# First group's layer in float32 from unsplit weights, with later down projections and moved units of attention

**Trace summary.** One profiled execution on the slowest core, in us unless ns is written; L12 is line 12 of the kernel. 1 busy time (PEld: TensorE's weight loads), 2 busy tenths in 40 slices (PEclk: granted clock), 3 DMA queues, 4 the chain that ended last, 5 costly groups with the idle time before them and its releaser, 6 DMA issues.

```text
span 903.7 us, 19330 instructions
## 1 busy us (share of the span) xinstructions
PE 880.4 (97%) x7890; PEld 731.4 (81%) x7890; DVE 516.4 (57%) x917; ACT 454.0 (50%) x859; POOL 69.5 (8%) x63
## 2 busy tenths in 40 slices
PE   7798899999999999999999999999999999999997
PEld 4787898888888888888888888888888888888885
DVE  6878975566555556633355655555454555454543
ACT  5876676666566666654677532332332232323222
POOL 3112211111111111100000100000000000000000
PEclk9999999999999999999999999999999999999999
DMA  8711223113111311500222200200200200200001
GB/s 280 221 59 48 86 78 114 44 34 89 45 45 63 101 45 33 183 3 1 71 88 88 70 1 1 70 1 0 70 1 1 70 1 0 71 1 1 35 1 38
DMA packets 22318, 50.86 MB, mean 56 GB/s; under 512 B 2384, under 2 KB 3152, under 8 KB 22224
## 3 DMA queue, kind: packets, MB, share of 16 engines
q1 hardware_dynamic: 22224, 49.55, 17.3%
HBM read 40.11 MB, written 9.44 MB: 55 GB/s over the span
## 4 chain that ended last, share of the span: by engine, by line
PE 90%; DVE 3%; DMA 2%; issue 2%; ACT 1%; POOL 1%; SPq 0%; DVEq 0%; ACTq 0%
PE h_ps L531 15%; PE h_ps L532 14%; PE h_ps L533 14%; PE y_ps L531 14%; PE y_ps L532 14%; PE y_ps L533 14%; PE att_ps L656 2%; PE att_ps L667 1%; DMA w_raw<-w 1%; DMA qkf_sb<-qkf 1%; PE att_ps L641 1%; PE att_ps L626 1%; PE att_ps L573 1%; DVE inv L995 0%; DVE g_lo L952 0%
## 5 line engine op out<-in xcount | busy, mean ns | idle before, releaser
L952 DVE TENSOR_TENSOR g_lo<-gate,g_hi 128x512 fp32r<-128x512 f32 (+1 forms) x208 | 136.4, 656 | 340.2 <-ACT g_hi L786 339.5
L531 PE MATMUL h_ps<-x_hi,w_hi 128*128 128x512 f32 (+1 forms) x624 | 238.1, 382 | 4.0 <-issue 1.5
L531 PE MATMUL y_ps<-g_hi,w_hi 128*128 128x512 f32 (+1 forms) x624 | 233.9, 375 | 7.0 <-DVE g_lo L952 6.1
L532 PE MATMUL h_ps<-x_lo,w_hi 128*128 128x512 f32 (+1 forms) x624 | 233.0, 373 | 0.0
L533 PE MATMUL h_ps<-x_hi,w_lo 128*128 128x512 f32 (+1 forms) x624 | 232.7, 373 | 0.0
L532 PE MATMUL y_ps<-g_lo,w_hi 128*128 128x512 f32 (+1 forms) x624 | 232.6, 373 | 0.0
L533 PE MATMUL y_ps<-g_hi,w_lo 128*128 128x512 f32 (+1 forms) x624 | 232.6, 373 | 0.0
L774 ACT ACTIVATE soft<-h_ps 128x512 f32<-128x512 f32 x96 | 57.4, 598 | 266.2 <-PE h_ps L533 265.0
L531 PEld LDWEIGHTS y_ps<-g_hi,w_hi 128*128 128x128 f32 x624 | 117.4, 188 | 30.5 <-DVE g_lo L952 9.7
L531 PEld LDWEIGHTS h_ps<-x_hi,w_hi 128*128 128x128 f32 x624 | 117.3, 188 | 28.0 <-issue 3.4
L533 PEld LDWEIGHTS h_ps<-x_hi,w_lo 128*128 128x128 f32 x624 | 117.4, 188 | 21.2
(11 more groups left out here) (91 smaller groups left out, 563.0 us busy)
## 6 DMA issues: line engine op xcount, KB each, us to landing
w_raw<-w SPq DMA_DIRECT2D x32, 384.0 KB, 6.6
qkf_sb<-qkf SPq DMA_DIRECT2D x24, 448.0 KB, 4.2
v_sb<-v SPq DMA_DIRECT2D x24, 256.0 KB, 4.8
qkf_sb<-qkf SPq DMA_DIRECT2D x24, 224.0 KB, 4.0
qkf_sb<-x_mid SPq DMA_DIRECT2D x6, 768.0 KB, 5.3
out<-y_sb SPq DMA_DIRECT2D x18, 256.0 KB, 2.2
x_mid<-y_sb SPq DMA_DIRECT2D x15, 256.0 KB, 2.3
x_mid<-y_sb SPq DMA_DIRECT2D x6, 128.0 KB, 1.8
```

Source lines behind the costliest of these rows:

```text
L531: nc.tensor.matmul(out_ap, hi1, hi2, start=start, stop=False, skip_group_check=True)
L532: nc.tensor.matmul(out_ap, hi1, lo2, start=False, stop=False, skip_group_check=True)
L952: nc.vector.tensor_tensor(g_lo[:, t % 2, 0:g.n], gate[:, t % 2, 0:g.n], g_hi[:, t % 2, 0:g.n].bitcast(F32), ALU.subtract).then_inc(glo_don ...
```

**Old kernel.**

| what | value |
|---|---|
| median of 3 runs | 905.78 us (904.86 to 906.82) |
| the profiled execution | 905.68 us, its span 903.7 us |
| PE busy | 880.4 us (97%), clock 0.9 or more of full speed in all 40 slices |
| PEld busy | 731.4 us |
| DVE busy | 516.4 us (57%) |
| ACT busy | 454.0 us (50%) |
| chain that ended last | PE 90%, DVE 3%, DMA 2%, issue 2% |
| loads of a weight slice in the first 80 us | 16 of 384 KB, median 7.9 us to landing |
| first group's first up projection | starts at 19.73 us |
| last operation on a gate of 256 columns (second group) | starts at 118.7 us |

**Computes.**

```python
# attention part: batch 4, heads 8, seq 768, head_dim 48
f = 1.0 / (1.0 + np.exp(-f_logit))
for t in range(S):
    state = f[:, :, t, :, None] * state + einsum('bhd,bhe->bhde', k[:, :, t], v[:, :, t])
    y[:, :, t] = einsum('bhd,bhde->bhe', q[:, :, t], state)
x = y.transpose(0, 2, 1, 3).reshape(3072, 384)
# first layer: w_in 384 x 2048, w_out 2048 x 384
h = x @ w_in
x = (np.maximum(h, 0) + np.log1p(np.exp(-np.abs(h)))) @ w_out
# second layer, weights of the same shapes
h = x @ w_in2
out = np.where(h >= 1, h, np.where(h <= -1, 0, (h + 1) ** 2 / 4)) @ w_out2
```

**Patch.** The first group (`plain`) multiplies raw float32 weights, x and gate: one float32 matmul for each product where three float32r matmuls stood, no high and low halves of its x and gate. Its x goes into `scores`, which unit 0 alone now uses; the raw slices stay in the ring until their down projection is done. The weights are still split for the groups behind it, now one slice in each slot from 3 on. The first two groups (`deep`) do the down projection three slots behind the up projection and not two, with the gates in four half buffers, and the copies of the first group's result come in slot 2 of the next group. The units of attention that feed the second and third group move by a slot or two. Not shown below: the new semaphore `xp_done`, `prep_at` taking `PREP_FAST` for units up to 8, and the orders of the prologues, which drop the splits that the first group doesn't need (VectorE's `main(0, 3)`, `main(1, 3)`, the fourth weight slice, the first gate).

```diff
@@ -19,17 +19,18 @@
 SIZES = ((2, 2, 4, 4, 4, 4, 4), (4, 4, 4, 4, 4, 4), (4, 4, 4, 4, 4, 4), (4, 4, 4, 4, 4, 4))
 NMAX = 4 * P
 PREP = (-5, -4, -3, -1)
-WHOLE = (0, 1, 3, 4)
+PREP_FAST = (-5, -4, -3, -2)
+WHOLE = (0, 1, 2, 3)
 WHOLE_PE = (0, 2, 3, 4)
 HALVES = (0, 1, 1, 2, 3)
 HALVES_FAST = (0, 1, 1, 2, 3)
-FAST_STEPS = (1, 4, 7, 10, 12)
+FAST_STEPS = (0, 3, 6, 9, 12)
+DEEP = 2
 HALF = 32
 REST = D - HALF
 HEAD = 2 * HALF
 T2 = P // 2
 FIRST = 2
-EARLY = 4
 CAP = 2.0 ** 40
 RAW = 6
 SLOTS = range(2, FT + 2)
@@ -63,6 +64,20 @@
         return self.unit * P
 
     @property
+    def plain(self):
+
+        return self.G == 0
+
+    @property
+    def deep(self):
+
+        return self.G < DEEP
+
+    def columns(self, t):
+        first = NMAX // 2 * (t // 2 % 2) if self.deep else 0
+        return slice(first, first + self.n)
+
+    @property
     def soft(self):
         return self.layer % 2 == 0
 
@@ -72,7 +87,7 @@
     for layer, sizes in enumerate(SIZES):
         unit = 0
         for i, size in enumerate(sizes):
-            xc = size if layer == 0 else KT
+            xc = (size if layer == 0 else KT) if G else 0
             out.append(Group(layer, i, G, unit, size, i == len(sizes) - 1, x, xc, soft, sq, G % 2))
             unit += size
             x += xc
@@ -90,7 +105,7 @@
 
 def make_steps():
 
-    out = {2: 7, 3: 12}
+    out = {2: 7, 3: 11}
     for u in range(B, UNITS + 1):
         out[u] = FT + FAST_STEPS[u - B] if u <= 2 * B else 2 * FT + 4 * (u - 2 * B - 1)
     return out
...
@@ -293,7 +313,7 @@
             return None if g.layer % 2 == 1 and g.last else GROUPS[g.G + 1]
 
         def scores_of(u):
-            return y_sb[:, 0:2].rearrange("p a (b t) -> p a b t", b=PAIRS) if u == 1 else scores
+            return scores if u == 0 else y_sb[:, 0:2].rearrange("p a (b t) -> p a b t", b=PAIRS)
 
         def k_tok_of(u):
             return y_sb[:, 2, 0:PAIRS * ROWS].rearrange("p (a b) -> p a b", a=PAIRS) if u == 1 else k_tok
@@ -337,7 +357,14 @@
 
         def first_splits(slot):
 
-            return range(slot + 4, min(slot + 5, FT)) if slot > 2 else range(EARLY, slot + 5)
+            return range(slot, slot + 1) if 3 <= slot < FT else range(0)
+
+        def splits_until(n):
+
+            return max(n + 1 - FT, 0)
+
+        def x_plain():
+            return scores[:].rearrange("p a b t -> p (a b t)")[:, 0:KT * FIRST * P].rearrange("p (k t) -> p k t", k=KT)
 
         def pool_splits(m):
 
@@ -376,6 +403,8 @@
             def load_w(m):
                 if m >= RAW:
                     slice_split(sp, m - RAW)
+                if RAW <= m < FT + RAW:
+                    sp.wait_ge(y_done, m - RAW + 1)
                 sp.dma_start(w_raw[:, m % RAW, :], w[m % (2 * FT)]).then_inc(w_in[m % RAW], 16)
 
             def load_x(g):
@@ -396,14 +425,11 @@
                 load_unit(2)
                 for m in range(4, RAW):
                     load_w(m)
-                for m in range(RAW, RAW + 3):
-                    load_w(m)
                 unit_left(0)
                 load_unit(3)
-                load_w(RAW + 3)
                 unit_left(1)
                 load_unit(4)
-                for m in range(RAW + 4, FT):
+                for m in range(RAW, FT):
                     load_w(m)
 
             def body(g):
...
@@ -532,8 +555,34 @@
                 nc.tensor.matmul(out_ap, hi1, lo2, start=False, stop=False, skip_group_check=True)
                 return nc.tensor.matmul(out_ap, lo1, hi2, start=False, stop=stop, skip_group_check=True)
 
+            def up_plain(g, t):
+                pe.wait_ge(w_in[t % RAW], 16 * (t // RAW + 1))
+                pe.wait_ge(xp_done, FIRST)
+                if t >= 2:
+                    pe.wait_ge(g_done, t - 1)
+                for k in range(KT):
+                    mm = nc.tensor.matmul(h_ps[t % 2][:, 0:g.n], w_raw[:, t % RAW, k * P:(k + 1) * P], x_plain()[:, k, :],
+                                          start=(k == 0), stop=(k == KT - 1), skip_group_check=True)
+                mm.then_inc(h_done, 1)
+
+            def down_plain(g, t):
+                pe.wait_ge(g_done, t + 1)
+                for k in range(KT):
+                    if t == 0:
+                        pe.wait_ge(y_ps_free[k], 1)
+                        if k == 1:
+                            pe.wait_ge(state_done, FIRST)
+                    mm = nc.tensor.matmul(y_ps[k][:, 0:g.n], w_raw[:, t % RAW, DM + k * P:DM + (k + 1) * P],
+                                          gate[:, t % 2, g.columns(t)], start=(t == 0), stop=(t == FT - 1),
+                                          skip_group_check=True)
+                    if t == FT - 1 and k < KT - 1:
+                        mm.then_inc(y_tile_done[k], 1)
+                mm.then_inc(y_done, 1)
+
             def up(g, t):
-
+                if g.plain:
+                    up_plain(g, t)
+                    return
                 slice_split(pe, FT * g.layer + t)
                 if t == 0:
                     pe.wait_ge(xlo_done, g.x_before + g.x_count)
@@ -547,14 +596,17 @@
                 mm.then_inc(h_done, 1)
 
             def down(g, t):
+                if g.plain:
+                    down_plain(g, t)
+                    return
                 n = FT * g.G + t
-                pe.wait_ge(glo_done, n + 1)
+                pe.wait_ge(glo_done, splits_until(n))
                 for k in range(KT):
                     if t == 0:
                         pe.wait_ge(y_ps_free[k], g.G + 1)
                     cw = slice(DM + k * P, DM + (k + 1) * P)
                     mm = three(y_ps[k][:, 0:g.n], w_hi[:, t, cw], w_lo[:, t, cw],
-                               g_hi[:, t % 2, 0:g.n], g_lo[:, t % 2, 0:g.n], t == 0, t == FT - 1)
+                               g_hi[:, t % 2, g.columns(t)], g_lo[:, t % 2, g.columns(t)], t == 0, t == FT - 1)
                     if t == FT - 1 and k < KT - 1:
                         mm.then_inc(y_tile_done[k], 1)
                 mm.then_inc(y_done, 1)
@@ -609,7 +661,10 @@
                 mm.then_inc(kv_done, 1)
 
             def main_whole(u):
-                pe.wait_ge(xlo_done, same_banks_before(u) + 1)
+                if u == 2:
+                    pe.wait_ge(xp_done, 1)
+                if u == 3:
+                    pe.wait_ge(xlo_done, 1)
                 turn_keys(u)
                 pe.wait_ge(state_done, same_banks_before(u) + 1)
                 score_whole(u)
@@ -697,7 +752,14 @@
                         up(g, slot)
                     elif nxt:
                         up(nxt, slot - FT)
-                    down(g, slot - 2)
+                    if not g.deep:
+                        down(g, slot - 2)
+                    elif slot > 2:
+                        down(g, slot - 3)
+                    elif g.G:
+                        down(GROUPS[g.G - 1], FT - 1)
+                    if g.deep and not nxt.deep and slot == FT + 1:
+                        down(g, FT - 1)
                     for u, s in main_at(g, slot, WHOLE_PE):
                         main(u, s)
                     if g.layer == 0 and g.last and slot == 3:
@@ -752,7 +814,6 @@
             up(LAYER0[0], 1)
             increment_whole(0)
             increment_whole(1)
-            pe.wait_ge(state_done, FIRST)
             for g in FIRST_RUN:
                 body(g)
             once_more(pe, general, again, body)
@@ -780,13 +841,16 @@
 
             def split_hi(g, t):
                 n = FT * g.G + t
+                if g.plain:
+                    return
                 act.wait_ge(g_done, n + 1)
-                if n >= 2:
-                    act.wait_ge(y_done, n - 1)
-                nc.scalar.activation(g_hi[:, t % 2, 0:g.n], gate[:, t % 2, 0:g.n], ACT.Copy).then_inc(ghi_done, 1)
+                act.wait_ge(y_done, n - 3 if g.deep else n - 1)
+                nc.scalar.activation(g_hi[:, t % 2, g.columns(t)], gate[:, t % 2, g.columns(t)], ACT.Copy).then_inc(ghi_done, 1)
 
             def copy_y(g):
                 act.wait_ge(y_sb_free, 16 * KT * (g.G + 1))
+                if g.G == 0:
+                    act.wait_ge(ya_done, B)
                 for k in range(KT - 1):
                     act.wait_ge(y_tile_done[k], g.G + 1)
                     nc.scalar.activation(y_sb[:, k, 0:g.n], y_ps[k][:, 0:g.n], ACT.Copy).then_inc(y_ps_free[k], 1)
@@ -824,7 +888,11 @@
                         act.wait_ge(kv_done, u)
                     nc.scalar.activation(k_tok_of(u).rearrange("p a b -> p (a b)"), banks(u)[2][:, 0:PAIRS * ROWS],
                                          ACT.Copy).then_inc(k_tok_done, 1)
-                if whole(u) and s == 2:
+                if u < FIRST and s == 2:
+                    act.wait_ge(ya_done, u + 1)
+                    nc.scalar.activation(x_plain()[:, :, u * P:(u + 1) * P],
+                                         banks(u)[2][:, 0:DM].rearrange("p (k t) -> p k t", k=KT), ACT.Copy).then_inc(xp_done, 1)
```

(64 more changed lines are left out.)

**Outcome.** The edit saved 0.64% of the run time.

The changed kernel takes 901.53 us (median of 13 runs, 900.91 to 904.38), the kernel before in the same 13 runs 907.82 us (904.86 to 910.69). The ratio is 0.9936, with a 95% interval of 0.9923 to 0.9949: faster by 0.64%, or 5.8 us (the two medians alone lie 6.3 us apart).

The account below looks back on a forecast made before the run. TensorE was taken as the bound, 880.4 of 903.7 us busy. 8 us more work against 10 to 11 us fewer gaps gave 2 to 3 us off: 903.4 us predicted, range 899.5 to 907.5.

Parts of the forecast that it names:

- 7 to 8 us more TensorE for float32: First group's 96 products: 0.43 to 0.45 us each as one float32 matmul, against 0.36 as three split; 7 to 8 us added.
- 10 to 11 us fewer gaps: TensorE's waits in the first two groups, for x, state, g_lo and y copies, were to shrink by 10 to 11 us.
- waits that stay: 1 to 2 us taken off the closed gaps, as raw weight slices leave their ring only after the down projection.
- the refills: Each TensorE gap also costs a refill: the matmul behind it lasts 0.39 instead of 0.28 us; no total given.
- a weight ring that starves TensorE: Six-deep ring waits for down projections, starving up projections 0.5 us a slot over 16 slots: about 909 us; slower given 0.20.
- the 1.5 us wait at the second group's start: TensorE's 1.5 us wait at the second group's up projections, expected to close as attention units feeding that group come earlier.
- g_lo waits: TensorE stands 5.7 us for the gate's low half; first group needs none now, and both groups project down one slot later.
- the net: Whole kernel: 8 us more TensorE work against 10 to 11 us fewer gaps, 2 to 3 us off.

**Why the prediction was right about the time and wrong about the cause.**

**The main cause.** The time fell by 0.64% because the units of attention moved. With only the units moved, and split halves and the old lag of the down projection everywhere, the kernel comes out at 0.9936 [0.9920, 0.9953] of the kernel before, the whole change at 0.9936 [0.9923, 0.9949]; with everything but the moved units it comes out at 1.0002. (TensorE's wait for the state sits later in all kernels tried; with the units in the old slots that shows no gain.) Of the moved units those count that are prepared and run beside the second group, units 4 to 8: with them put back alone the ratio is 1.0002 again. And of the two edits to them the earlier last stage of preparation carries more: with that alone put back the kernel takes 908.99 us, with the steps alone put back 903.71, against 901.53.

**By what.** Two in-order queues fed TensorE late. On GpSimd the keys of unit 8, whose load had not landed, stood ahead of the ready queries of unit 7: 2.4 us of TensorE in the old slots with float32, 1.27 us in the trace of before. Swapping just these two multiplies brought the old slots from 1.0002 to 0.9973. On VectorE the scale of one unit's queries and the scans of the next fell into one slot, some 5 us without a gap, and TensorE waited 0.6 and 1.3 us for two totals behind them. With this clump alone put back, TensorE waits 7.5 us in the second group, and 1.1 in the changed kernel. Part of the clump's length is GpSimd: between 66 and 125 us VectorE has 7 operations that last over 0.25 us longer than others of their kind in the kernel before, 5.9 us in all, and 4 with 3.3 us in the changed kernel, every one of them during a multiply on GpSimd. What that overlap alone is worth in the kernel's time wasn't tried.

**Where the sum held.** The prediction took 7 to 8 us more TensorE for float32: a product took 0.433 us (three in 1.30), 0.073 us more than three split matmuls, and 96 products make 7.0 us. It took 10 to 11 us fewer gaps: the gaps between 19 and 125 us went from 13.2 us to 2.35, which is 10.9 fewer. That this fits is in part luck. The terms that the prediction listed make 10.0 us, less 1 to 2 for waits that stay, with at most 1.3 for the refills behind 12 gaps; that is 8.0 to 10.3, not 10 to 11. The waits for totals and queries, 2.6 us in both groups together, weren't listed and closed too. Its rival, a weight ring that starves TensorE, didn't come: no wait of PE in the changed kernel ends with a load of weights, and its loads land in a median 3.4 us, against 7.9 in the kernel before.

**The step that failed: who gets the credit.** The prediction gave the closed gaps mostly to float32, which needs no low half of the gate (g_lo), and to the down projection one slot later; for the moved units it sized only the 1.5 us wait at the second group's start. The runs say otherwise. Float32 alone: 0.9997 [0.9984, 1.0009]; it does shorten the first group, from 49.55 to 47.79 us, but no time comes off the whole. Taken out of the changed kernel it leaves 898.73 us, 2.8 us less than 901.53 (four runs, and the intervals of the ratios overlap: 0.9883 to 0.9938 and 0.9923 to 0.9949); on top of the moved units with the old lag it is worth little (900.86 us without it, 900.38 with it). The later down projection: taken out of the changed kernel it leaves 900.38 us, so nothing is lost. It pays only where the halves are still split (892.84 to 890.55 us at the last y copy, 2.3 us). The two overlap: both answer the same g_lo waits, and either one makes the other idle. The g_lo waits were the largest entry of the profile of before (5.7 us up to 120 us), and with only the units moved they still stand, at 6.7 us; what went is the rest, the late x, totals and queries of the second group. All gaps from 19 us on went from 13.2 to 8.7 us there, 4.6 us fewer, and the last y copy starts 5.2 us earlier. The prediction had no term for the small entries (0.7 us for totals and 1.3 us for queries in the second group of before), and they are the part that costs nothing to close, while the gaps for g_lo were bought with 7.0 us of TensorE.

**The term that was mis-sized: the net.** 2 to 3 us was forecast (903.4 from 905.78), 5.8 us measured. At the last y copy the traces are 6.5 us apart, where the sum of gaps less work gives 10.9 - 7.0 = 3.9. The added work was the term too large: TensorE's busy time rose by 4.4 us (880.4 to 884.8) and not by 7.0, and 10.9 - 4.4 are the 6.5. The prediction named the refill behind each gap but put no number on it: 13 gaps fewer, at 0.11 us each, are 1.4 us of busy time saved. The other 1.2 us between 7.0 and 4.4 aren't accounted for. Against this, a term that wasn't in the sum: from the last y copy to the end of the span every kernel with float32 in the first group takes 7.7 to 8.2 us, and each with split halves 5.7 to 5.9. That takes 2.4 us back, and leaves the 4.1 us by which the two traced spans differ. The traces show where it sits: in the changed kernel SyncE's last branch, around the second run that isn't taken, starts at 896.8 us and the drain behind it at 899.3; in the kernel before they start at 903.0 and 903.5. Why the branch takes longer wasn't tried.

**The base.** The three runs of before that the forecast started from had a median of 905.78 us; 13 runs had 907.82. The traced execution of before, at a clock of 0.999, is one of the quickest. Runs of the kernels with the late queries spread more: of the ten with all but the moved units the spans go from 904.0 us at a clock of 0.998 to 907.5 at 0.995, while the four with only the units moved stay within 898.7 to 900.1 at 0.998 or 0.999. In the trace with units 4 to 8 put back the clock fell to half for about 3.4 us behind the 2.4 us wait. So the closed waits may save more in a median run than in the traced one. For before itself this is argued from the clocks of its runs, and not seen in its trace; and the clock isn't all of it, as its spans go from 902.7 to 905.9 us at the same clock of 0.998. That 903.4 lies near 901.53 is partly luck too: the forecast started 2.0 us below the median that 13 runs gave, and its 2.4 us off 907.82 would have been 905.4.

**What to carry to other kernels.**

Where several stages share in-order engines, read for each gap of the bottleneck what the releasing engine did in the 5 us ahead of it: a clump of two units' preparation in one slot, or an operation that waits for a load ahead of one that is ready, costs more than the wait's own entry shows, and moving it by one slot cost nothing here. When a change bundles several remedies for the same gap, take each out alone and put each in alone; here one of three carried all of the gain that shows, and the kernel without the largest edit, float32 for a whole group, was 2.8 us faster in the medians, where the down projection was late enough already.

**What the runs showed of the hardware.**

- A float32 matmul of 256 columns steps at 0.433 us, three float32r matmuls of 256 columns at 0.36 us together. The profile books a float32 matmul as two records (96 for the 48 up products).
- Some VectorE operations last longer while GpSimd multiplies 112x512 float32 (1.3 us): a scan 1.52 us and not 0.42, a subtraction of 384 columns (`x_lo`) 1.61 and not 0.55. In the kernel before and the changed one all 11 operations between 66 and 125 us that last over 0.25 us longer than their kind overlap such a multiply. Operations that read PSUM, as the gate's (0.42 us), ran beside it at their usual length.
- The clock can fall behind a short gap. In one trace TensorE stood for 2.40 us, with a gap of 1.34 us some 7 us ahead of it, ran again at 105.12 us, and had a granted clock of 0.50 (1.2 GHz) from about 105.7 to 109.1 us. In the trace of float32 alone the clock is 0.50 from 109.1 to 112.5 us, behind a 2.40 us gap that ends at 109.2. In a third kernel's trace the same 2.40 us gap left the clock at 1.00. The Trainium skill says in "TensorE: Matmul & The Clock Gate", under "What's actually happening", that the clock gate has just two levels and falls to 1.2 GHz when the array has been idle; the traces agree on both levels, and the three of them show that the same gap doesn't always do it.
- The stretch from the last y copy to the end of the span takes 7.7 to 8.2 us in the eight traces with the float32 group and 5.7 to 5.9 in the three with split halves, with the same stores in it. The difference lies on SyncE, between the end of its last branch and its last drain: 0.46 us in each of the three, 2.4 to 2.6 us in each of the eight. This was not expected, and its cause is open.
